# First head set apart, expert value weights loaded early, causal mask by VectorE, inverse sums through DRAM: four edits to one fused kernel

## What was changed

The first head's high part goes to a buffer of its own, so its low part can be moved without waiting for the copies of the high part; VectorE then makes the hash bits before the low part, and the two small loads of `proj` go to GpSimd's queue. The raw value weights go to the space of the raw q and k, not of the probabilities, and are loaded a step earlier. In attention the last pair's inverse sums are widened by GpSimd and turned by TensorE; for the other pairs the row DMA stands behind the moves of the next head, not among them. In the experts the inverse sums of all pairs but the last go as rows to DRAM and come back by broadcast DMAs (one transpose in slot 2, the first store in slot 6 instead of 5), and VectorE adds the mask in PSUM ahead of each row minimum, in place of the mask matmul.

```diff
-            qk = [sb(f"qk{n}", [P, S], F32) for n in range(2)]
+            qk_all = sb("qk", [P, 2, S], F32)
+            qk = [qk_all[:, n, :] for n in range(2)]
...
-            wvg_raw = prob_all[:, :, :, :].rearrange("p b a n -> p (b a n)")[:, 0:VGW]
+            wvg_raw = qk_all[:, :, :].rearrange("p a n -> p (a n)")[:, 0:VGW]
...
+            rinv_w = v_nat[0][:, :, :, :].rearrange("p a t d -> p (a t d)").rearrange("p (t h d) -> p t h d", t=NT, h=2)
...
-                return () if p < 1 else (2,)
+                return () if p < 1 else (2, 3) if p == PAIRS else (2,)
...
+            def by_rows(p):
+                return mixes_in(p) and p < PAIRS
...
                     sp.dma_start(bit_rows[n], bits[:, :].bitcast(F32)).then_inc(bits_out, 16)
                     sp.wait_ge(lo_done, n_split(p, h, i))
                     sp.dma_start(klm_[low], lo_[low]).then_inc(operands_moved[n], 16)
-                    if h == 0 and mixes_in(p):
-                        put_rows(p, i)
-                    sp.wait_ge(k_moved[n], n_kk[n](p, "kk1", i))
+                    if p >= 0:
+                        sp.wait_ge(k_moved[n], n_kk[n](p, "kk1", i))
                     sp.dma_start(qhl_[low], lo_[up]).then_inc(bits_moved[n], 16)
...
-                sp.wait_ge(hash_zeroed, 1)
-                sp.dma_start(hash_f[0:D, 0:NB], proj).then_inc(hash_loaded, 16)
                 sp.dma_start(qk[0][0:D, :], q_d[0]).then_inc(qk_loaded[0], 16)
...
+                        if h == 0 and by_rows(p):
+                            put_rows(p, i)
                             widen(p, i)
...
                     if p == PAIRS - 1:
                         sp.dma_start(mlp_all[:, :], w_qk.rearrange("p c e n -> p (c e n)")).then_inc(w_loaded[0], 16)
+                        sp.dma_start(wvg_raw, w_vg.rearrange("p c n -> p (c n)")).then_inc(w_loaded[1], 16)
...
-                sp.wait_ge(turn_done, n_turn(PAIRS, (1, 1)))
-                sp.dma_start(wvg_raw, w_vg.rearrange("p c n -> p (c n)")).then_inc(w_loaded[1], 16)
...
             def pool_part(pool):
                 pool.memset(hash_f[:, :], 0.0).then_inc(hash_zeroed, 1)
+                pool.wait_ge(hash_zeroed, 1)
+                pool.dma_start(hash_f[0:D, 0:NB], proj).then_inc(hash_loaded, 16)
+                pool.dma_start(hash_f[D:P, 3 * NB:4 * NB], proj).then_inc(hash_loaded, 16)
                 pool.memset(ident[:, :], 0.0).then_inc(const_tmp, 1)
...
+                pool.wait_ge(rinv_ready, n_den(PAIRS, 1))
+                for h in range(2):
+                    pool.tensor_tensor(rinv_w[:, :, h, :], ones[:, :].unsqueeze(1).broadcast_to([P, NT, D]),
+                                       rinv[h].unsqueeze(2).broadcast_to([P, NT, D]), ALU.mult).then_inc(last_wide, 1)
...
+                    if p == PAIRS:
+                        pe.wait_ge(last_wide, 2)
+                        wait_side(pe, p, ("R", n), i)
+                        for j in range(HT):
+                            ins = pe.transpose(side[:, j * P:(j + 1) * P],
+                                               rinv_w[:, n * HT + j, :, :].rearrange("p h d -> p (h d)"), ident[:, :])
+                        ins.then_inc(side_filled, 1)
+                        return
...
+                        if (p, h) == (0, 0):
+                            pe.wait_ge(first_q_hi, 1)
...
+                    if p == PAIRS:
+                        act.copy(rinv_b[:, cols(n)], side[:, 0:HALF]).then_inc(last_rinv_b, 1)
+                        return
...
-                act.wait_ge(hash_zeroed, 1)
-                act.dma_start(hash_f[D:P, 3 * NB:4 * NB], proj).then_inc(hash_loaded, 16)
                 act.dma_start(qk[0][D:P, :], k_d[0]).then_inc(qk_loaded[0], 16)
                 act.wait_ge(scale_ready, 2)
                 act.activation(sbias[:, 0, :], scale_qk[:, :], ACT.Exp)
-                split_hi_part(-1, 1, 0)
+                act.wait_ge(qk_loaded[0], 32)
+                act.activation(first_hl, qk[0][:, :], ACT.Copy, scale=scale_qk[:, :]).then_inc(hi_done, 1)
                 act.wait_ge(hi_done, n_split(-1, 1, 0))
-                first = [t[0][:, :].bitcast(F32) for t in (qhl, khh, qm)]
-                act.dma_start(first[1][0:D], first[0][D:P]).then_inc(k_moved[0], 16)
-                act.dma_start(first[1][D:P], first[0][D:P]).then_inc(k_moved[0], 16)
+                first = first_hl.bitcast(F32)
+                act.dma_start(khh[0][0:D, :].bitcast(F32), first[D:P]).then_inc(k_moved[0], 16)
+                act.dma_start(khh[0][D:P, :].bitcast(F32), first[D:P]).then_inc(k_moved[0], 16)
                 act.wait_ge(qm_zeroed, 1)
-                act.dma_start(first[2][D:P], first[0][0:D]).then_inc(operands_moved[0], 16)
+                act.dma_start(qm[0][D:P, :].bitcast(F32), first[0:D]).then_inc(operands_moved[0], 16)
...
+                    if p == PAIRS:
+                        dve.wait_ge(last_rinv_b, half + 1)
+                    else:
+                        dve.wait_ge(rinv_b_loaded, n_wide(p, 1, i))
...
-                split_lo_part(-1, 1, 0)
                 dve.wait_ge(bit_const, 2 + 3 * NQ)
                 keep_bits(-1, 1, 0)
+                dve.wait_ge(hi_done, n_split(-1, 1, 0))
+                dve.scalar_tensor_tensor(out=lo[0][:, :], in0=qk[0][:, :], scalar=scale_qk[:, :],
+                                         in1=first_hl.bitcast(F32), op0=ALU.mult, op1=ALU.subtract).then_inc(lo_done, 1)
+                dve.tensor_copy(qhl[0][0:D, :], first_hl[0:D, :]).then_inc(first_q_hi, 1)
...
-            later = sb("later", [P, P], BF16)
-            identb = sb("identb", [P, P], BF16)
+            later = sb("later", [P, P], F32)
...
-                return (3, 4) if g >= 1 else ()
+                return (3, 4) if g == LAST else (2,) if g >= 1 else ()
...
-                return () if g < 1 else (4, 5) if g == LAST else (5, SLOTS - 1)
+                return () if g < 1 else (4, 5) if g == LAST else (6, SLOTS - 1)
...
+                    rows = h == 1 and 1 <= g < LAST
+                    if rows:
+                        sp.wait_ge(e_rows_ready, g)
+                        sp.dma_start(e_rows_d, e_rows[:, :]).then_inc(e_rows_out, 16)
                     sp.wait_ge(e_moved[h], k * 64 + 32)
                     sp.dma_start(kk[up], kk[low]).then_inc(e_moved[h], 16)
                     sp.dma_start(lo_[up], lo_[low]).then_inc(e_moved[h], 16)
+                    if rows:
+                        sp.wait_ge(e_rows_out, 16 * g)
+                        for hh in range(2):
+                            row = e_rows_d[hh * NT:(hh + 1) * NT, :].rearrange("t p -> (t p)").unsqueeze(0).broadcast_to([D, S])
+                            sp.dma_start(e_rinv_b[hh * D:(hh + 1) * D, :], row).then_inc(e_rinv_b_loaded, 16)
...
+                    if g == LAST:
+                        pool.wait_ge(e_rinv_ready, c_pair(g, 0))
+                    for h in range(2 if g == LAST else 0):
...
+                    if g < LAST:
+                        pe.wait_ge(e_rinv_ready, c_pair(g, 0))
+                        wait_side(g, ("R", n))
+                        pe.transpose(side[0:2 * NT, 0:P], e_rinv[:, :, :].rearrange("p h t -> p (h t)"),
+                                     ident[:, :]).then_inc(e_side, 1)
+                        return
...
-                        mine = a <= t * P < b
                         pe.matmul(o, e_qq[h][:, w], e_kk[h][:, a:b], start=True, stop=False)
-                        ins = pe.matmul(o, e_qq[h][:, w], e_lo[h][:, a:b], start=False, stop=not mine)
-                        if mine:
-                            ins = pe.matmul(flat(s % 2)[:, w], identb[:, :], later[:, :], start=False, stop=True)
+                        ins = pe.matmul(o, e_qq[h][:, w], e_lo[h][:, a:b], start=False, stop=True)
...
-                            act.copy(e_rinv_b[:, off(n)], side[:, 0:HALF]).then_inc(e_rinv_b_ready, 1)
+                            if g < LAST:
+                                act.copy(e_rows[:, :], side[0:2 * NT, 0:P]).then_inc(e_rows_ready, 1)
+                            else:
+                                act.copy(e_rinv_b[:, off(n)], side[:, 0:HALF]).then_inc(e_rinv_b_ready, 1)
...
-                            dve.wait_ge(e_rinv_b_ready, c_half(g, n))
+                            if g < LAST:
+                                dve.wait_ge(e_rinv_b_loaded, 32 * g)
+                            else:
+                                dve.wait_ge(e_rinv_b_ready, n + 1)
...
                             dve.wait_ge(e_scored, c_slot(g, s))
+                            if (g, s) == (0, 0):
+                                dve.wait_ge(e_const, 2)
+                            own = flat(s % 2)[:, n - P:n]
+                            dve.tensor_tensor(own, own, later[:, :], ALU.add).then_inc(e_masked, 1)
+                            dve.wait_ge(e_masked, c_slot(g, s))
```

(50 more changed lines are left out.)

## The computation

```python
mask = q_bucket[:, :, :, None] == k_bucket[:, :, None, :]          # buckets: signs of q @ proj, k @ proj
attn = softmax(where(mask, scale * q @ k.T, -1e9));  x = attn @ v   # (2, 8, 768, 64) -> (2, 768, 512)
for e in range(4):                                                  # experts, causal
    a = softmax(where(causal, -1e9, scale * (x @ wq[e]) @ (x @ wk[e]).T))
    out += top2_gate(x @ w_gate)[e] * (a @ (x @ wv[e]) @ wo[e])
k = relu(mix_k(out) @ w_k); r = sigmoid(mix_r(out) @ w_r); result = r * (k * k @ w_v)
```

## The kernel as it stood

| | |
|---|---|
| time, median of 3 runs (lowest to highest) | 557.95 us (557.71 to 559.05) |
| the profiled execution's own time, and its span | 560.67 us, 558.9 us |
| TensorE busy (share of the span) | 537.4 us (96%) |
| VectorE busy | 379.2 us (68%) |
| ScalarE busy | 337.9 us (60%) |
| TensorE busy from 14 to 280 us | 258.35 of 266 us |
| TensorE, VectorE, ScalarE busy from 356 to 371 us (end of the experts' last scores) | 13.69, 10.93, 10.49 of 15 us |
| first score matmul, first value product of the experts, first matmul of the last stage's own loop | 14.30, 245.82, about 393.6 us |

### Its profile

The page is one execution under the profiler, slowest core; times in us unless marked ns, Lnnn a source line. Parts: engine busy times, 40 slices in busy tenths (PEclk is TensorE's granted clock), DMA queues, the critical chain, the costliest instruction groups (busy, mean ns, idle before and its releaser), DMA issues.

```text
span 558.9 us, 9681 instructions
## 1 busy us (share of the span) xinstructions
PE 537.4 (96%) x3288; PEld 430.0 (77%) x3288; DVE 379.2 (68%) x786; ACT 337.9 (60%) x729; POOL 17.5 (3%) x32
## 2 busy tenths in 40 slices
PE   5889999999999999989999999989999999999997
PEld 4767766777777777669877888758978978988986
DVE  3687867777777777652655347577889994992581
ACT  2687768787777777834676555666755750830420
POOL 2000000000000000000040101010100000000000
PEclk9799999999999999999999999999999999999999
DMA  5745545555555545035222331204221001001001
GB/s 145 191 123 130 154 128 139 139 141 137 146 135 148 134 122 169 2 106 109 61 57 57 92 77 23 57 2 139 87 76 38 20 1 44 13 2 56 1 1 56
DMA packets 27090, 48.37 MB, mean 87 GB/s; under 512 B 4432, under 2 KB 12208, under 8 KB 26928
## 3 DMA queue, kind: packets, MB, share of 16 engines
q1 hardware_dynamic: 26656, 47.13, 32.1%
q10 hardware_dynamic: 400, 0.79, 0.6%
HBM read 21.12 MB, written 4.77 MB: 46 GB/s over the span
## 4 chain that ended last, share of the span: by engine, by line
PE 71%; DVE 12%; ACT 7%; DMA 4%; issue 4%; SPq 1%; DVEq 0%; ACTq 0%; POOL 0%; POOLq 0%
PE mixed L556 10%; PE turned L536 9%; PE score L523 8%; PE score L1523 6%; PE score L524 5%; PE score L1043 5%; PE mixed L1523 5%; PE side L1523 4%; PE turned L1523 3%; PE mixed L1043 3%; PE mixed L1150 2%; PE turned L1125 2%; PE side L1043 2%; PE score L1110 2%; DVE sq L1653 2%
## 5 line engine op out<-in xcount | busy, mean ns | idle before, releaser
L704 DVE TENSOR_REDUCE smin<-score 128x1 f32<-128x768 f32 x96 | 91.7, 955 | 33.5 <-PE score L524 30.2
L618 ACT ACTIVATE prob<-score,sbias,ssc 128x768 f32<-128x768 f32 x96 | 95.4, 994 | 17.2 <-DVE sbias L707 14.7
L632 ACT COPY probT<-turned 128x384 f32<-128x384 f32 x144 | 63.7, 477 | 35.6 <-PE turned L536 35.4
L523 PE MATMUL score<-arena 128*128 128x384 f32 x192 | 75.7, 394 | 6.4 <-ACT prob L618 3.6
L536 PE MATMUL turned<-ident,prob 128*128 128x128 f32 x576 | 79.2, 274 | 0.9 <-ACT probT L632 0.9
L536 PEld LDWEIGHTS turned<-ident,prob 128*128 128x128 f32 x576 | 68.9, 141 | 5.7 <-issue 1.7
L556 PE MATMUL mixed<-probT,v_nat 128*64 128x384 f32 x360 | 67.8, 498 | 0.0
L523 PEld LDWEIGHTS score<-arena 128*128 128x128 f32 x192 | 36.8, 192 | 37.9 <-issue 30.4
L524 PE MATMUL score<-arena 128*128 128x384 f32 x192 | 66.0, 344 | 0.0
L1349 DVE TENSOR_REDUCE e_smin<-score 128x1 f32<-128x128 f32 (+5 forms) x48 | 29.4, 618 | 18.3 <-PE score L1113 18.3
L1667 DVE RECIPROCAL res<-res 128x512 f32<-128x512 f32 x12 | 40.2, 3353 | 0.4
(11 more groups left out here) (164 smaller groups left out, 1037.1 us busy)
## 6 DMA issues: line engine op xcount, KB each, us to landing
arena<-arena SPq DMA_DIRECT2D x45, 192.0 KB, 3.3
arena<-early SPq DMA_DIRECT2D x32, 192.0 KB, 3.4
early<-early SPq DMA_DIRECT2D x32, 192.0 KB, 3.0
qk<-in_qT_dram SPq DMA_DIRECT2D x16, 192.0 KB, 3.7
v_nat<-in_v_dram SPq DMA_DIRECT2D x8, 384.0 KB, 3.2
rinv_b<-rinv_rows_d SPq DMA_DIRECT2D x16, 192.0 KB, 3.4
out_dram<-res SPq DMA_DIRECT2D x12, 256.0 KB, 2.0
qk<-in_kT_dram SPq DMA_DIRECT2D x15, 192.0 KB, 3.8
```

What stands on the lines that cost most here:

```text
L523: pe.matmul(o, qhl[h][:, w], khh[h][:, cols(n)], start=True, stop=False)
L618: act.activation(prob[s % 2][:, :, :], score[s % 2][:, :, 0:HALF], ACT.Exp, bias=sbias[:, s % 2, :], scale=ssc[:, s % 2, :], accum_out=ssu ...
L632: act.copy(*turned_copy(p, s, half)).then_inc(probT_act, 1)
L704: dve.tensor_reduce(smin[:, b, :], score[b][:, :, 0:HALF], AX.XY, ALU.min).then_inc(min_ready, 1)
```

## Forecast, written ahead of the run

TensorE, busy 96% of the span, was taken as the bound: an edit counts where it shortens TensorE's work or a shared wait. Start 1.5 - attention 0.5 + value weights 0.8 + experts 2.0 = 3.8 us off: 554.2 us, range 550.5 to 558.5.

## Measured

The edit cost 2.0% of the run time.

| | before | changed |
|---|---|---|
| time, median | 558.29 us (4 runs, 557.71 to 559.05) | 569.56 us (4 runs, 568.03 to 570.73) |
| ratio, 95% interval | | 1.0198 (1.0174 to 1.0222) |
| profiled execution, its span | 560.67 us, 558.9 us | 568.03 us, 566.4 us |
| TensorE, VectorE, ScalarE busy | 537.4, 379.2, 337.9 us | 537.9, 392.1, 334.5 us |

What follows compares the result with a forecast made beforehand.

Steps and rivals of the forecast that it cites:

- The late row DMA: Attention's steady part: row DMA about 1 us later, mostly hidden because TensorE stays busy through VectorE's waits; 0.5 us lost.
- The mask on VectorE: Experts: 48 mask matmuls gone saves 3.4 us; of 48 adds of about 0.3 us some 6 lie open, 1.8 us.
- The experts' inverse sums: Experts: 15 of 18 transposes go, about 1.6 us; second step's first store may wait about 1 us for its broadcast.
- four terms for the experts: Experts: mask matmuls 3.4 and transposes 1.6 us gained, open adds 1.8 and store wait 1 us lost; net 2.0 gained.
- The start: Before the first score matmul: hash bits first and q load not behind proj loads, 1.0 to 2.0 us off, say 1.5.
- The value weights: Where experts begin: early load removes TensorE's 1.68 us wait, six transposes and perhaps a GpSimd wait come; 0.8 us gained.
- the other side: Waits become TensorE's: 1 us in each of 7 attention steps, half the adds exposed (7 us); about 564.7 us; slower 0.16.

## Review

### Why the prediction was wrong

The prediction was 554.2 us, faster by 3.8; the kernel took 569.56 us against 558.29. The main cause of the slowdown is the place of one small DMA: the row DMA of attention's inverse sums, put behind the next head's moves in SyncE's queue. Put there alone in the kernel before it costs 7.8 us by the medians (ratio 1.0140, of 559.8 us), some 5 us of it also where the granted clock was 1.00 in both; taken back alone in the changed kernel it gives 6.3 us by the medians (563.26 against 569.56) and 6.85 us of attention in the traces. The causal mask on VectorE is second (ratio 1.0049 alone, 2.7 us), the experts' inverse sums through DRAM third (0.9 us by the traces, which the times do not tell from nothing).

**The late row DMA: "most of it hidden: 0.5 us lost in all".** This step failed. The delay itself was estimated well: about 1 us, and the broadcasts went out 1.14 us later. What failed was the reason given for hiding it, that TensorE stays busy through VectorE's wait. VectorE waits in program order, so the row minimum of the same slot stands behind the store, then the exponential, then the score matmuls that reuse the PSUM buffer and the transposes. In one pair step VectorE's store came at 108.65 us after a wait of 2.96, the exponential at 110.36 after 2.15, and TensorE then lost 0.40 and 0.23 us in two places. Before, VectorE waited 1.33 us at this place, the exponential 0.53, and TensorE lost nothing: there was slack, but less than the delay. With the broadcasts 1.14 us and the store 1.7 us later, 1.04 us came out in each pair step. The chain of work that ended last shows the same: TensorE's share of it fell from 71% to 49%, and was 71% again with the row DMA back, so a pair step was no longer set by TensorE but by a chain of three DMAs, the store, the minimum and the exponential. The rows of before had the warning: VectorE was already waiting for this very DMA in all seven steps, 10.8 us in all. A wait that is just covered is not a wait with room.

The Trainium skill, DMA: Bandwidth & Descriptors, section "Anatomy of one DMA — SWDGE (gpsimd) path", says that a DMA's fixed cost of about 2 us is mostly the confirmation that the last byte has landed. The trace agrees in size, for a queue of SyncE: the row DMA took 1.84 us until the broadcast that reads it could go.

**The mask on VectorE: 3.4 us saved on TensorE, 1.8 us exposed.** The second part was mis-sized and misplaced. The add took 0.29 us, as estimated, but it does not lie open in some 6 tiles at the end of the last scores only: the exponentials' wait for the minimum grew from 15.0 to 28.2 us over 48 tiles, and with the mask matmul back in the changed kernel the first expert step was 1.62 us shorter and the second 1.74. That a slot of scores and transposes alone does not fill TensorE, and that two score buffers let it run ahead by two tiles only, is read from the kernel; no run varied it. Little of the saving was seen: behind the second step the changed kernel was 0.42 us shorter than with the matmul back. In the whole stage it took 149.82 us, not 146.88. So saving 0.07 us of TensorE per tile and paying 0.29 us in the chain that feeds it lost 2.7 us net (by the ratio of the mask alone).

**The experts' inverse sums: 1.6 us saved, about 1 us of waiting.** The wait was foreseen but not its place. It is not the broadcast that came late: the first store had been moved from slot 5 to slot 6, where it stands behind another subtraction on VectorE, and TensorE's next projection needs its PSUM bank. TensorE waited 1.91 us and ran the projection and the next scores at the lower clock. With the old sums and slot 5 back the second expert step took 28.16 us, not 30.46, and the stretch behind it 89.36, not 87.93: the fewer transposes gave about 1.4 us there, close to the forecast, and the second step lost 2.3. (The forecast's own four terms for the experts, 3.4 + 1.6 - 1.8 - 1.0, give 2.2 us and not 2.0.)

**The start: 1.0 to 2.0 us.** The first score came only 0.27 us earlier (14.03 against 14.30). The hash bits went ahead of the low part, as foreseen, but at 7.94 us and not before 7.57. The two loads of `proj` on GpSimd's queue held up its own work (0.69 and 0.52 us of issuing), so that the identity matrix and with it TensorE's warming transposes began at 3.33 us and not at 1.63. The hash products stand behind these transposes and began at 6.93, not at 5.78; the weights themselves, ready at 6.33, did not come last. This is read from the traces; no run moved the loads back. With this start, the early value weights and the last pair's new sums, and the other three parts as before, the kernel still gains 1.7 us; most of that, by the traces, is that TensorE kept its clock in the first pair step.

**The value weights: 0.8 us.** TensorE's wait of 1.68 us went, but a wait of 0.47 us for GpSimd and six transposes came; the forecast's own figures, 1.68 less two groups of 0.55, leave 0.58. From the second store of the seventh pair step to the first expert projection in the second bank the changed kernel takes 16.78 us; three kernels with the old order take 17.18 (before), 16.54 (the mask on VectorE alone) and 16.95 (the row DMA moved alone). No gain can be told.

The forecast named the other side: waits that become TensorE's, 7 us in attention and half the adds, 564.7 us. The first came almost as named (6.85 us in the traces), and the adds cost more than they saved. The gains of 7.3 us set against it came only in part: the transposes' 1.6 us nearly, the start's 1.5 with 0.27 us at the first score, the value weights' 0.8 not to be told, the mask's 3.4 with 0.42 us net behind the second expert step; and in the second expert step the moved store cost 2.3 us, where the forecast had 1 us for another wait.

### What to carry to other kernels

When an engine already waits for a transfer, look at how much slack stands behind that wait before moving the transfer's issue by even 1 us; a shared issuing queue runs in order, so a DMA placed after one that waits on DRAM inherits that wait. An instruction taken from the busiest engine and given to another can cost nearly its full time in the wait of the engine behind it, where that chain feeds the busy engine: here 0.25 to 0.28 us of 0.29 in a tile, on average. A busy share of 95% does not say that the engine sets the pace; the chain of work that ended last does. When edits come in a bundle, time each alone: here a gain of 1.7 us hid behind three losses.

### What the runs showed of the hardware

TensorE's granted clock fell after a short wait. In the changed kernel's stretches around the store in slot 6 (stretch, busy us and counts by engine, granted clock, DMA share, GB/s):

```profile
297.00:301.00 4.00, 1.98 (x12) 1.31 (x10) 2.73 (x7) 1.74 (x4) 0.00 (x0) 1.00 0.07 21
301.00:305.00 4.00, 3.86 (x16) 3.89 (x17) 1.28 (x4) 1.45 (x4) 0.00 (x0) 0.64 0.00 0
```

After a wait of 1.91 us, in a stretch in which TensorE was busy for 1.98 of 4 us, the clock of the next stretch averages 0.64 (0.50 in the slices of 1 us from 303 to 305 us), and the projection of 12 matmuls took 3.33 us where others took 2.33. With the row DMA back the wait was 1.90 us, the clock of the next stretch 0.61 and the projection 3.45 us. With the mask matmul back the wait was 1.53 us and the clock stayed at 1.00. The Trainium skill, TensorE: Matmul & The Clock Gate, Part 1, has two levels, 1.2 and 2.4 GHz, set by how busy the engine has been. The rows agree on the levels: in the stretches shown here slices of 1 us read 0.50, 1.00 or, where the clock changes, a value between.

At the start of the kernel before, after a wait of 2.6 us for the first score's operands, the clock of its first 8 us of scores was:

```profile
14.00:18.00 4.00, 2.56 (x9) 2.08 (x9) 2.29 (x6) 1.08 (x2) 0.00 (x0) 0.59 1.01 278
18.00:22.00 4.00, 4.00 (x16) 3.87 (x17) 1.80 (x6) 2.58 (x5) 0.00 (x0) 0.55 0.80 186
```

With the new start the wait was 1.58 us and the clock stayed at 1.00 from 14 to 26 us. That is not a rule: the kernel before with only the row DMA moved waited 2.62 us there and kept its clock. From the first score to the second store of the first pair step the kernel before took 49.57 us and the changed kernel with the row DMA back 47.92, so the lower clock there is worth some 1.6 us, an estimate from these two.

A load of 6 columns through GpSimd's queue came late: issued at 1.29 and 1.97 us, in use at 5.97; through SyncE's and ScalarE's queues, issued at 0.89 and 0.90, it was in use at 3.23. The Trainium skill, DMA: Bandwidth & Descriptors, section "SWDGE vs HWDGE vs iDMA", says that descriptors of GpSimd's DMAs are made by software and those of SyncE and ScalarE by hardware, with faster setup. The trace agrees in direction, with some 1.7 us between the two (4.0 us from the second issue, against 2.3), but after the change loads of q and k went out ahead of it, and no run separates the two.
